# A fused attention and two feed-forward blocks in fp32: u and out products in three rows of 512 tokens instead of four of 384

**Profile.** One profiled execution on the slowest core, in us unless ns is written; L12 is line 12 of the kernel. 1 busy time (PEld: TensorE's weight loads), 2 busy tenths in 40 slices (PEclk: granted clock), 3 DMA queues, 4 the chain that ended last, 5 costly groups with the idle time before them and its releaser, 6 DMA issues.

```text
span 327.3 us, 6556 instructions
## 1 busy us (share of the span) xinstructions
PE 322.2 (98%) x2754; PEld 294.4 (90%) x2754; DVE 174.4 (53%) x266; ACT 146.0 (45%) x250; POOL 114.5 (35%) x132
## 2 busy tenths in 40 slices
PE   8999999999999999999999999999999999999996
PEld 4677888888889999999999999999999988888886
DVE  1555455554298489965434335899999970000000
ACT  2666554555677560000022226988888841010101
POOL 3666452223189887743388770000000000000000
PEclk9999999999999999999999999999999999999999
DMA  7986566452040002110013221111110002010101
GB/s 275 409 323 249 191 234 216 156 184 86 3 114 0 2 0 60 39 33 2 0 32 98 64 65 20 34 46 32 32 35 0 0 8 91 32 66 32 64 32 67
DMA packets 11262, 28.04 MB, mean 86 GB/s; under 512 B 1504, under 2 KB 1760, under 8 KB 11232
## 3 DMA queue, kind: packets, MB, share of 16 engines
q1 hardware_dynamic: 11232, 27.61, 24.6%
HBM read 24.46 MB, written 3.15 MB: 84 GB/s over the span
## 4 chain that ended last, share of the span: by engine, by line
PE 96%; POOL 1%; issue 1%; ACT 1%; DVE 0%; POOLq 0%; ACTq 0%
PE psum L412 85%; PE psum L503 4%; PE psum L472 3%; PE psum L488 2%; PE psum L512 2%; PE psum L448 1%; POOL wu_r L356 1%; DVE x_r L654 0%; DVE x_r L652 0%; POOL p_sb L977 0%; ACT wu_r L345 0%; ACT at_sb L775 0%; POOL warm L957 0%; ACT ob L943 0%; ACT x_f L782 0%
## 5 line engine op out<-in xcount | busy, mean ns | idle before, releaser
L412 PE MATMUL psum<-y_r,i_hi 128*128 128x384 f32 x256 | 64.9, 334 | 0.0
L412 PE MATMUL psum<-sg_r,vn_r 128*128 128x384 f32 x288 | 50.1, 334 | 0.0
L412 PEld LDWEIGHTS psum<-sg_r,vn_r 128*128 128x128 f32 x288 | 49.9, 188 | 0.0
L412 PEld LDWEIGHTS psum<-y_r,i_hi 128*128 128x128 f32 x256 | 46.2, 188 | 0.0
L412 PE MATMUL psum<-y_r,i_lo 128*128 128x384 f32 x128 | 42.8, 334 | 0.0
L892 ACT ACTIVATE y_r<-yw 128x384 fp32r<-128x384 f32 x16 | 8.4, 526 | 62.4 <-DVE yw L717 62.4
L412 PE MATMUL psum<-x_r,wu_r 128*128 128x384 f32 x192 | 35.9, 339 | 0.0
L412 PE MATMUL psum<-wv_r,x_r 128*128 128x512 f32 x144 | 35.3, 394 | 0.1
L412 PE MATMUL psum<-gated_r,wo_r 128*128 128x384 f32 x192 | 33.4, 334 | 0.0
L412 PEld LDWEIGHTS psum<-gated_r,wo_r 128*128 128x128 f32 x192 | 33.3, 188 | 0.0
L412 PEld LDWEIGHTS psum<-x_r,wu_r 128*128 128x128 f32 x192 | 33.0, 188 | 0.2
(11 more groups left out here) (86 smaller groups left out, 538.0 us busy)
## 6 DMA issues: line engine op xcount, KB each, us to landing
raw<-weights SPq DMA_DIRECT2D x29, 256.0 KB, 2.6
qk_sb<-qk SPq DMA_DIRECT2D x11, 656.0 KB, 6.3
v_sb<-v_win SPq DMA_DIRECT2D x12, 512.0 KB, 4.4
result<-ob SPq DMA_DIRECT2D x11, 256.0 KB, 2.0
raw_e<-weights SPq DMA_DIRECT2D x8, 256.0 KB, 6.8
qk_sb<-qk SPq DMA_DIRECT2D x2, 328.0 KB, 3.1
b_bc<-b_sg SPq DMA_DIRECT2D x1, 384.0 KB, 4.2
result<-ob SPq DMA_DIRECT2D x2, 128.0 KB, 1.8
```

The lines of the kernel that those rows point to most:

```text
L412: last = nc.tensor.matmul(psum[0:m, bank, 0:n], stat(a, t), mov(b, t), start=(t == 0 and i == 0), stop=(t == tiles - 1 and i == 2))
```

**Starting point.**

| | before |
|---|---|
| median of 3 runs | 329.62 us (329.43 to 329.95) |
| profiled execution, its own time / span | 329.49 / 327.3 us |
| TensorE (PE) busy | 322.2 us, 98% |
| VectorE (DVE) busy | 174.4 us, 53% |
| ScalarE (ACT) busy | 146.0 us, 45% |
| GpSimd (POOL) busy | 114.5 us, 35% |
| TensorE in the chain that ended last | 96% |
| granted TensorE clock | 1.00 in every stretch |

**Reference program.**

```python
def reference(q, k, v, mem_k, mem_v, moe_*, moe2_*):       # B=2, 8 heads, S=768, head_dim 64
    # chunks of 32 queries see 8 memory keys and a window of 16 + 32 + 8 keys
    x = attention(q, k, v, mem_k, mem_v)                    # -> [2, 768, 512]
    # first block
    h = gelu_tanh(x @ w_in)                                 # 512 -> 1024
    u, v = h[..., :512], h[..., 512:]
    v_n = (v - mean(v)) / sqrt(var(v) + 1e-6) * g_ln
    v_s = einsum('ts,bsd->btd', w_sg, v_n) + b_sg           # spatial product, over tokens
    y = x + (u * v_s) @ w_out                               # out product
    # second block
    h = relu(y @ w_in2)                                     # 512 -> 1024
    c = conv over tokens, 3 taps per channel
    return (h * sigmoid(c)) @ w_out2
```

**Modification.** The u and out products are made in three rows of 512 tokens (`TR`) over the two batches of 768 put end to end, 12 tiles each instead of 16. The spatial product, which can't cross a batch, keeps 16 tiles, of 512, 256, 256 and 512 tokens by group of four. u tiles are placed anew among the attention steps: steps 5 and 9 have none. The attention's opening has 6 steps instead of 5, the ring `yw` has 4 slots instead of 6, the splits behind the out tiles move, and the middle row of y is written in two pieces, one for each batch.

```diff
+TR, NR = 512, B * S // 512
+SG_TILES = ((0, 0, TR), (0, TR, S - TR), (1, 0, S - TR), (1, S - TR, TR))
...
-B_W2 = B_WO + 2 * B * KT
+B_W2 = B_WO + NR * KT
...
-F_ORDER = (("v", 0), ("v", 1), ("v", 2), ("u", 0, 0), ("u", 0, 1), ("v", 3), ("u", 0, 2), ("v", 4),
-           ("u", 0, 3), ("v", 5), ("u", 1, 0), ("v", 6), ("u", 1, 1), ("v", 7), ("u", 1, 2), ("v", 8),
-           ("u", 1, 3), ("v", 9), ("u", 2, 0), ("v", 10), ("u", 2, 1), ("v", 11), ("u", 2, 2), ("u", 2, 3),
-           ("u", 3, 0), ("u", 3, 1), ("u", 3, 2), ("u", 3, 3))
+F_ORDER = (("v", 0), ("v", 1), ("v", 2), ("v", 3), ("u", 0, 0), ("u", 0, 1), ("v", 4), ("u", 0, 2), ("v", 5),
+           ("u", 0, 3), ("v", 6), ("v", 7), ("u", 1, 0), ("v", 8), ("u", 1, 1), ("v", 9), ("u", 1, 2), ("v", 10),
+           ("u", 1, 3), ("v", 11), ("u", 2, 0), ("u", 2, 1), ("u", 2, 2), ("u", 2, 3))
+U_STEP = {6: (0, 1), 7: (0, 2), 8: (0, 3), 10: (1, 0), 11: (1, 1), 12: (1, 2), 13: (1, 3)}
...
-CLOSE_STEPS, ATTN_STEPS = 5, NU + 2
+CLOSE_STEPS, ATTN_STEPS = 6, NU + 2
...
-SPLIT_WO = {(1, 3, 5, 6, 8, 10, 12, 13)[i]: C_I2 + i for i in range(N_I2)}
+SPLIT_WO = {(0, 1, 3, 4, 6, 7, 9, 10)[i]: C_I2 + i for i in range(N_I2)}
...
+def y_count(k):
+
+    return k + 1 if k < KT else 2 * k - 2 if k < 2 * KT else k + KT + 1
+
+
+def y_parts(r):
+
+    if r == 0:
+        return ((0, 0, 0, TR),)
+    if r == 1:
+        return ((0, TR, 0, S - TR), (1, 0, S - TR, TR))
+    return ((1, S - TR, 0, TR),)
...
-        tmp = at("tmp", R_CONV, [P, 2, TB], F32)
-        yw = at("yw", R_U, [P, 6, TB], F32)
+        tmp = at("tmp", R_2, [P, 2, TR], F32)
+        yw = at("yw", R_U, [P, 4, TR], F32)
...
-            for r in range(2 * B):
-                b, t0 = r // 2, (r % 2) * TB
+            for g, (b, t0, n) in enumerate(SG_TILES):
...
-                    product(4 + k % 4, P, TB, lambda h, t: vn_r[:, h, b * ST + t, d * P:(d + 1) * P],
-                            lambda h, t: sg_r[:, h, t, t0:t0 + TB], ST).then_inc(tile_b, 1)
+                    product(4 + k % 4, P, n, lambda h, t: vn_r[:, h, b * ST + t, d * P:(d + 1) * P],
+                            lambda h, t: sg_r[:, h, t, t0:t0 + n], ST).then_inc(tile_b, 1)
...
-            for r in range(2 * B):
-                pe.wait_ge(gated_lo, KT * (r + 1))
+            for r in range(NR):
+                pe.wait_ge(gated_lo, KT * (1, 3, 4)[r])
...
-                    product(4 + k % 4, P, TB, lambda h, t: wo_r[:, h, t, m * P:(m + 1) * P],
+                    product(4 + k % 4, P, TR, lambda h, t: wo_r[:, h, t, m * P:(m + 1) * P],
...
-                pool.wait_ge(y_hi, k + 1)
-                nc.gpsimd.tensor_tensor(y_r[:, b, 1, m, t0:t0 + TB], yw[:, k % 6, :],
-                                        f32(y_r[:, b, 0, m, t0:t0 + TB]), ALU.subtract)\
-                    .then_inc(y_lo, 1)
+                pool.wait_ge(y_hi, y_count(k))
+                for b, t0, c0, c1 in y_parts(r):
+                    nc.gpsimd.tensor_tensor(y_r[:, b, 1, m, t0:t0 + c1 - c0], yw[:, k % 4, c0:c1],
+                                            f32(y_r[:, b, 0, m, t0:t0 + c1 - c0]), ALU.subtract).then_inc(y_lo, 1)
                 if k in SPLIT_WO:
                     split_lo(pool, SPLIT_WO[k])
```

More of the change, by code:

```diff
@@ L145, in build @@
         vn_r = at("vn_r", R_B, [P, 2, B * ST, HALF_FF], F32R)
-        v_h = at("v_h", R_B, [P, B * ST, HALF_FF], F32)
-        u_h = at("u_h", R_B + 18 * KB, [P, KT, TB], F32)
+        v_h = at("v_h", R_B, [P, 8, HALF_FF], F32)
+        u_h = at("u_h", R_B + 16 * KB, [P, KT, TR], F32)
         y_r = at("y_r", R_B, [P, B, 2, KT, S], F32R)
@@ L227, in v_raw @@
         def v_raw(a):
-            if a < 9:
+            if a < 8:
                 return v_h[:, a, :].rearrange("p (j t) -> p j t", j=KT)
-            return u_x[:, 0, :, (a - 9) * TQ:(a - 8) * TQ]
+            return u_x[:, 0, :, (a - 8) * TQ:(a - 7) * TQ]
         def vw_slot(a):
@@ L241, in u_at, with u_tile, gated_tile @@
             if r == 0:
-                return u_x[:, 0, d, TB:2 * TB]
-            return u_x[:, 1, d, (r - 1) * TB:r * TB]
-        def gated_at(r, part, d):
-            g = (r - 1) % (2 * B)
-            return gated_r[:, part, d, g * TB:(g + 1) * TB]
+                return u_x[:, 0, d, TR:2 * TR]
+            return u_x[:, 1, d, (r - 1) * TR:r * TR]
+        def u_tile(g, d):
+            if g in (0, 3):
+                return u_at(0 if g == 0 else 2, d)
+            return u_at(1, d)[:, (g - 1) * (S - TR):g * (S - TR)]
+        def gated_at(r, part, d):
+            c0 = (r - 1) % NR * TR
+            return gated_r[:, part, d, c0:c0 + TR]
+        def gated_tile(g, part, d):
+            if g in (0, 3):
+                return gated_at(0 if g == 0 else 2, part, d)
+            return gated_at(1, part, d)[:, (g - 1) * (S - TR):g * (S - TR)]
         def hg_r(b, part, f):
@@ L436, in weights_ready @@
                         pe.wait_ge(w_lo, C_U + t + 1)
-                    pe.wait_ge(x_lo, 3 * (i + 1))
-                    last = product(f_bank(f), P, TB, lambda h, t: wu_r[:, h, t, d * P:(d + 1) * P],
-                                   lambda h, t: x_r[:, h, t, i * TB:(i + 1) * TB], KT,
+                    pe.wait_ge(x_lo, 4 * (i + 1))
+                    last = product(f_bank(f), P, TR, lambda h, t: wu_r[:, h, t, d * P:(d + 1) * P],
+                                   lambda h, t: x_r[:, h, t, i * TR:(i + 1) * TR], KT,
                                    weights_ready if (i, d) == (0, 0) else None)
@@ L531, in _ @@
                     keep_busy(FILL_VALUES)
-            f_tile(F_AT["v", 2])
+            f_tile(F_AT["v", CLOSE_STEPS - 3])
             f_tile(F_AT["u", 0, 0])
@@ L539, in _ @@
                     transposes(i - 1)
-                f_tile(F_AT["v", i - 2] - 1)
+                if i in U_STEP:
+                    f_tile(F_AT[("u",) + U_STEP[i]])
                 f_tile(F_AT["v", i - 2])
@@ L550, in _ @@
                 for d in range(KT):
-                    k = B_VS + r * KT + d
+                    k = B_VS + g * KT + d
                     if k < 4:
@@ L573, in _ @@
             for b in range(B):
-                pe.wait_ge(y_lo, 2 * KT * (b + 1))
+                pe.wait_ge(y_lo, y_count((2, 3)[b] * KT - 1))
                 for f in range(FT):
@@ L688, in _ @@
             for k in range(2 * B * KT):
-                r, d = k // KT, k % KT
+                g, d = k // KT, k % KT
+                b, t0, n = SG_TILES[g]
                 dve.wait_ge(tile_b, B_VS + k + 1)
-                if r < 2 * B - 1:
-                    dve.wait_ge(u_ok, k + 1)
-                else:
[L694 to L697, removed]
+                if g < 3:
+                    dve.wait_ge(u_ok, (0, KT, KT)[g] + d + 1)
+                else:
+                    dve.wait_ge(free_f, F_AT["u", 2, d] + 1)
@@ L698, in _ @@
+                nc.vector.scalar_tensor_tensor(out=tmp[:, k % 2, 0:n], in0=psum[:, 4 + k % 4, 0:n],
+                                               scalar=g_sb[:, d:d + 1], in1=b_bc[:, t0:t0 + n],
                                                op0=ALU.mult, op1=ALU.add).then_inc(free_b, 1)
                 dve.wait_ge(free_b, B_VS + k + 1)
-                link(nc.vector.tensor_tensor(u_at(r, d), tmp[:, k % 2, :], u_at(r, d), ALU.mult))
-                if r == 1 and d == 0:
+                link(nc.vector.tensor_tensor(u_tile(g, d), tmp[:, k % 2, 0:n], u_tile(g, d), ALU.mult))
@@ L702, in _ @@
+                if g == 1 and d == 0:
                     dve.wait_ge(v_ok, B * ST)
-                if r == 2 and d == 0:
+                if g == 3 and d == 0:
                     dve.wait_ge(gated_lo, KT)
-                nc.vector.tensor_copy(gated_at(r, 0, d), u_at(r, d)).then_inc(gated_hi, 1)
+                nc.vector.tensor_copy(gated_tile(g, 0, d), u_tile(g, d)).then_inc(gated_hi, 1)
                 if k in SPLIT_VS:
                     split_hi(dve, SPLIT_VS[k])
-            for k in range(2 * B * KT):
+            for k in range(NR * KT):
@@ L711, in _ @@
                 r, m = k // KT, k % KT
                 dve.wait_ge(tile_b, B_WO + k + 1)
-                if k < 6:
+                if k < 4:
                     dve.wait_ge(gated_lo, 2 * B * KT)
                 else:
-                    dve.wait_ge(y_lo, k - 5)
-                nc.vector.tensor_tensor(yw[:, k % 6, :], psum[:, 4 + k % 4, 0:TB],
-                                        x_f[:, m, r * TB:(r + 1) * TB], ALU.add).then_inc(free_b, 1)
+                    dve.wait_ge(y_lo, y_count(k - 4))
@@ L719, in _ @@
+                nc.vector.tensor_tensor(yw[:, k % 4, :], psum[:, 4 + k % 4, 0:TR],
+                                        x_f[:, m, r * TR:(r + 1) * TR], ALU.add).then_inc(free_b, 1)
                 if k in SPLIT_WO:
@@ L743, in hg_lo_part @@
                                         ALU.subtract).then_inc(hg_lo, 1)
-            dve.wait_ge(y_lo, 2 * B * KT)
+            dve.wait_ge(y_lo, y_count(NR * KT - 1))
             for s in range(3):
@@ L792, in evict @@
```

(34 more changed lines are left out.)

**Predicted.** TensorE, busy for 98% of the span, was taken to set the end. Matmuls -1.3, wait at the out border +1.6 and attention +0.7 made +1.0 us: 330.6 us, between 329.3 and 331.8.

**After the run.**

| | before | after |
|---|---|---|
| median | 329.56 us (16 runs) | 331.74 us (16 runs) |
| profiled execution, its own time / span | 329.49 / 327.3 us | 331.24 / 329.1 us |
| TensorE matmuls | 2754 | 2658 |

The account below looks back on a forecast made before the run.

Parts of the forecast that it names:

- The price of a matmul: TensorE, u and out products: 0.416 ns per column plus about 13 ns per matmul; 96 matmuls fewer save 1.3 us.
- The wait at the out product's end: Border from out to next product: last split's chain takes 4.0 us against 2.4 left, so TensorE waits about 1.6 us.
- The light steps of attention: Attention: two more steps with a v tile alone wait for GpSimd's normalised rows, 0.7 us for both.
- The forecast's other way out: Whole kernel: GpSimd's part ends in time, light steps are covered, only the 96 matmuls count: 328.4 us; faster given 0.14.

**Why the forecast of +1.0 us fell short of +2.2 us.**

**The main cause.** The change saves 1.3 us of matmuls, as forecast, and opens two waits of 1.5 us each on TensorE, which is 98% busy and has nothing else to do in them, and a smaller one of 0.5 us in attention step 5. One of the large ones is where the out product hands over to the next product, the other in attention step 9, which lost its u tile. With the last weight splits moved one out tile earlier, the kernel took 330.29 instead of 331.74 us; with v tile 6 moved into step 9 alone, 330.08 us; with both, 328.89 us, against 329.4 us for the kernel before on the same chip. The two large waits are therefore what turned a gain into a loss.

**The price of a matmul: right.** A column costs 0.416 ns and each matmul 13 ns besides, so 96 matmuls fewer were to save 1.3 us. Over the kernel the u tiles took 33.60 instead of 34.25 us, and the out product, once its wait was gone, 32.64 instead of 33.29 us: 0.65 us each. The spatial product, half of it 256 and half 512 wide, was to stay the same and did: 49.92 and 49.94 us.

On this the Trainium skill, "TensorE: Matmul & The Clock Gate", section "Back-to-back issue gap", gives about 131 ns for a matmul of 512 columns with its weight load, and N/2.4 + 2.5 ns for an isolated one, 216 ns at 512. Here the measured spacing of 512 columns, fp32r with a weight load for every matmul, is 226 ns, that of 384 is 173 and that of 256 is 120: the slope agrees with the second formula, the fixed part is 13 instead of 2.5 ns, and the first figure isn't reached. The measurement decides.

**The wait at the out product's end: right.** The last split followed tile 10 of 12, with one tile of 2.7 us behind it, and its chain of four operations, 512 elements wide, was put at 4.0 us against 2.4 us that TensorE had left; 1.6 us of wait was forecast. Measured: 3.95 us from tile 10's readiness (190.05) to the split's end (194.00), 2.5 us left to TensorE (until 192.6), and a wait of 1.48 us, the difference of 34.12 and 32.64 us.

**The light steps of attention: the step that failed.** The forecast put 0.7 us in all on two more steps without a u tile, by analogy with step 4 of the kernel before, whose transposes wait 0.5 us for GpSimd's normalised rows. In step 5 the analogy held: the step lost 0.48 us, and its v tile started 0.25 us after these rows were ready, as in step 4. In step 9 it failed: no wait for GpSimd came, and in its place the v tile waited 1.51 us for another operand. Together the two steps cost 2.0 us instead of 0.7; these 1.3 us are what the forecast missed. Behind the opening, a v tile uses the x whose attention product was made in the same step. VectorE first takes the maxima and shifts the scores of that step, then makes x's high and low parts; they end at 66.37 us, while TensorE's transposes let it go on at 65.01. A u tile between hid this: in the kernel before, x was ready 0.8 us before the v tile's start. The opening steps do not have this trait, because their v tile uses x of the step before. So for step 9 the analogy came from a step with a different order of dependences. The kernel before with only the v and the u tile of step 9 swapped took 331.09 us, 1.7 us more, with the same wait of 1.5 us in its timeline: the order alone makes it.

**What is left.** Matmuls -1.3, out border +1.5, step 9 +1.5 and step 5 +0.5 make +2.2 us, which is what the medians differ by. In the profiled executions the stages grow by 2.35 us; the largest piece beyond these four is a pause of 0.18 us in step 6. In step 5 TensorE also pauses within the scores, by 0.4 us in the changed kernel, and that pause falls into the time in which it would have waited for GpSimd: in the kernel with v tile 6 moved it is missing and step 5 is no shorter. Its likely cause, late instructions, is not shown by a run.

**The forecast's other way out** was that both waits would be covered and only the matmuls would count, 328.4 us. With both edits the kernel comes near it, 328.89 us; step 5, which takes 0.65 us too long there, is enough to make up the difference.

The page's busy shares could not have told any of this. The Trainium skill, "Perfetto Trace Analysis", section "Identifying the Most-Contended Engine", advises judging TensorE by the share of the peak arithmetic that it reaches and by the busy share of its weight loads, rather than by that of its matmuls. Here weight loads went from 294.4 us (90%) to 276.1 us (84%) while the time grew by 0.8%: the share fell because 96 loads of 0.19 us are gone, and it doesn't say where TensorE stood waiting.

**What to carry to other kernels.**

When work is taken out of a step of a pipelined loop, list every operand of what is left in the step, with the time its producer ends, and not only the wait that another light step happens to show: the removed tile may have been the cover of a different operand. When tiles become fewer and wider, lead times that were counted in tiles change: "two tiles of 2.08 us ahead of the end" became "one of 2.7 us", while the chain behind a tile grew with its width. A wait is best measured from start to start and against the end of its operand: step 5's wait for GpSimd shows in no list of waits, since a pause of another kind stood in the same time. Both repairs here were reorderings that added no instruction, and were worth more (2.85 us) than the saving they protected (1.3 us).

**What the runs showed of the hardware.**

- At the full clock (granted 1.00 in all six traces) the spacing of matmuls is linear in their columns down to 256, though the records give each weight load 188 ns: 120 ns for 256 columns is well below it. Stretches of 384-wide matmuls show weight loads busy for 100% of the time (33.30 of 33.30 us in the out product before), and yet the loads do not set the pace there; the wider matmuls cost as much for each column.
- TensorE paused for 0.4 to 1.0 us within a sequence of 64 small matmuls, at the same place in three of four kernels with the same opening, without a semaphore that ends it. Each time it went on 2.2 to 2.3 us after the start of a 16 KB transfer of the instruction queue; where that transfer started 0.9 us or more earlier in the trace (29.28 us), there was no pause. That the one causes the other is not shown.
